# Block means of the values: one product over all columns of the array, or two over separate column groups

### Which function is being tuned?

```python
k_sum = k.reshape(B, H, nb, block, D).max(axis=3)
v_sum = v.reshape(B, H, nb, block, D).mean(axis=3)
scores_l = scale * np.matmul(q, k.transpose(0, 1, 3, 2))      # only |i - j| < 16 is kept
scores_s = scale * np.einsum('bhsd,bhnd->bhsn', q, k_sum) + np.log(block)
a = softmax(np.concatenate([scores_l_m, scores_s], axis=-1))
v_all = np.concatenate([v, v_sum], axis=2)
x = np.matmul(a, v_all)
...
x = moe(x)          # top-1 expert of 8, relu, 512 -> 1024 -> 512, 1536 tokens
out = moe2(x)       # mish, 512 -> 2048 -> 512
```

### What does the change do?

The one product of 128 stationary columns and 512 moving columns for each tile of v becomes two: the even heads (256 moving columns, taken as four runs of 64) with 32 stationary columns that land at partitions 32 to 63, and the odd heads likewise at partitions 96 to 127. `mean_w` shrinks from 128 to 32 columns a tile and is used by both. Both products write columns 0 to 255 of the bank, in different partitions, and the copies read there.

```diff
-        mean_w = sa("mean_w", [P, T, P])
+        mean_w = sa("mean_w", [P, T, BLOCK])
...
             r0 = odd * HALF + 2 * WINDOW
-            src = bank[r0:r0 + NSUM, at, :].rearrange("p (c n) -> p c n", c=NPAIR)[:, :, odd * D:(odd + 1) * D]
+            src = bank[r0:r0 + NSUM, at, 0:HG * D].rearrange("p (c d) -> p c d", c=NPAIR)
...
-            mw = mean_w[:, :, :].rearrange("p t (a n) -> p t a n", a=2)[:, :, :, 2 * WINDOW:2 * WINDOW + NSUM]
+            mw = mean_w[:, :, 0:NSUM]
...
             g.affine_select(out=mw, in_=mw, compare_op=ALU.is_ge, fill=0.0, base=0,
-                            pattern=[[P, T], [0, 2], [-BLOCK, NSUM]], channel_multiplier=1).then_inc(s["means_made"], 1)
+                            pattern=[[P, T], [-BLOCK, NSUM]], channel_multiplier=1).then_inc(s["means_made"], 1)
...
             g.affine_select(out=mw, in_=mw, compare_op=ALU.is_ge, fill=0.0, base=BLOCK - 1,
-                            pattern=[[-P, T], [0, 2], [BLOCK, NSUM]], channel_multiplier=-1).then_inc(s["means_made"], 1)
+                            pattern=[[-P, T], [BLOCK, NSUM]], channel_multiplier=-1).then_inc(s["means_made"], 1)
...
-                    last = pe.matmul(bank[:, at, :], mean_w[:, t, :], v_tile[:, b * T + t, :], start=(t == 0), stop=(t == T - 1))
+                    for odd in range(2):
+
+                        r0 = odd * HALF + 2 * WINDOW
+                        vt = v_tile[:, b * T + t, :].rearrange("p (c two d) -> p c two d", two=2, d=D)[:, :, odd]
+                        last = pe.matmul(bank[r0:r0 + BLOCK, at, 0:HG * D].rearrange("p (c d) -> p c d", c=NPAIR), mean_w[:, t, :], vt,
+                                         start=(t == 0), stop=(t == T - 1), tile_position=(0, r0))
                 last.then_inc(s["vsum_psum"], 1)
```

### What did one profiled run look like?

How to read it: one execution, slowest core, us unless ns; L and a number is a source line. 1 busy time by engine, 2 the same in 40 slices (tenths; PEclk the granted TensorE clock), 3 DMA queues, 4 the chain that set the end, 5 groups by cost and what they waited for, 6 DMA issues and landing times.

```text
span 614.9 us, 9245 instructions
## 1 busy us (share of the span) xinstructions
PE 561.6 (91%) x2965; PEld 462.2 (75%) x2966; DVE 420.4 (68%) x893; ACT 284.3 (46%) x567; POOL 61.3 (10%) x103
## 2 busy tenths in 40 slices
PE   5699999981679999999999999999899999999994
PEld 3388778881467888788888777778688888888883
DVE  6767666648685344623325799999978878888873
ACT  3466567653353224422314566555544444444441
POOL 4200000001440010000121000000110000200002
PEclk9899999995679999999999999999999999999998
DMA  9844312315777001100012233210010000100001
GB/s 196 187 105 98 95 36 70 105 52 197 250 159 285 17 17 34 18 17 17 17 34 69 69 102 104 82 55 2 17 52 1 1 0 0 59 9 0 0 1 68
DMA packets 57628, 41.45 MB, mean 67 GB/s; under 512 B 33408, under 2 KB 47744, under 8 KB 57600
## 3 DMA queue, kind: packets, MB, share of 16 engines
q1 hardware_dynamic: 52912, 34.23, 19.8%
q0 software_dynamic: 2464, 6.83, 3.8%
q10 hardware_dynamic: 2224, 0.04, 0.2%
HBM read 38.32 MB, written 6.30 MB: 73 GB/s over the span
## 4 chain that ended last, share of the span: by engine, by line
PE 66%; DVE 18%; ACT 6%; issue 5%; DMA 2%; DVEq 1%; POOL 1%; POOLq 0%; SPq 0%; ACTq 0%
PE bank L819 14%; PE bank L805 13%; PE bank L785 11%; PE bank L767 9%; PE bank L541 6%; PE bank L612 3%; DVE w_split_all L1362 2%; PE bank L586 2%; ACT act_l L1001 2%; DVE act_r L1349 2%; DVE g_split L1375 2%; DVE e_split L1261 2%; DVE act_e L1343 2%; PE bank L617 2%; ACT act_l L1003 2%
## 5 line engine op out<-in xcount | busy, mean ns | idle before, releaser
L819 PE MATMUL bank<-w_split_all,g_split 128*128 128x512 f32 x564 | 138.6, 395 | 2.3 <-ACT w_raw L1018 1.6
L805 PE MATMUL bank<-yT,w_split_all 128*128 (+1 forms) x576 | 139.0, 390 | 0.8 <-DVE w_split_all L1362 0.8
L819 PEld LDWEIGHTS bank<-w_split_all,g_split 128*128 128x128 f32 x564 | 105.4, 189 | 29.2 <-ACT g_split L1011 5.2
L805 PEld LDWEIGHTS bank<-yT,w_split_all 128*128 128x128 f32 x576 | 108.4, 188 | 24.0 <-issue 1.2
L767 PE MATMUL bank<-e_split,xT_slot 128*128 128x512 f32 x312 | 75.4, 399 | 0.8 <-ACT xT_slot L945 0.8
L785 PE MATMUL bank<-e_split,hT_slot 128*128 128x512 f32 x312 | 74.6, 395 | 0.0
L1307 DVE TENSOR_SCALAR h_slot<-bank 128x512 f32<-128x512 f32 x26 | 17.7, 689 | 80.7 <-PE bank L767 80.7
L767 PEld LDWEIGHTS bank<-e_split,xT_slot 128*128 128x128 f32 x312 | 60.2, 193 | 14.0 <-issue 1.2
L1001 ACT ACTIVATE act_l<-act_e,twos 128x512 f32<-128x512 f32 x48 | 34.8, 725 | 73.6 <-DVE act_e L1343 73.6
L785 PEld LDWEIGHTS bank<-e_split,hT_slot 128*128 128x128 f32 x312 | 58.0, 189 | 11.4
L995 ACT ACTIVATE act_e<-bank 128x512 f32<-128x512 f32 x48 | 28.6, 595 | 48.0 <-PE bank L805 48.0
(11 more groups left out here) (189 smaller groups left out, 738.3 us busy)
## 6 DMA issues: line engine op xcount, KB each, us to landing
e_raw<-in_moe_w_dram SPq DMA_DIRECT2D x32, 512.0 KB
w_raw<-in_moe_w_in_dram SPq DMA_DIRECT2D x16, 256.0 KB, 2.8
w_raw<-in_moe_w_out_dram SPq DMA_DIRECT2D x16, 256.0 KB, 3.0
k_raw<-in_k_dram SPq DMA_DIRECT2D x6, 512.0 KB, 6.3
q_raw<-in_q_dram SPq DMA_DIRECT2D x12, 256.0 KB, 3.1
v_tile<-in_v_dram SPq DMA_DIRECT2D x12, 256.0 KB, 4.8
x_store<-x_tile SPq DMA_DIRECT2D x12, 256.0 KB, 2.1
v_side<-v_tile SPq DMA_DIRECT2D x8, 80.0 KB, 3.0
```

The source lines that it names most:

```text
L805: last = pe.matmul(bank[:, HIDDEN_BANKS[f % 4], :], w_split(f)[:, wp, 0, c * P:(c + 1) * P], yT[:, yp, c, bass.ds(b * TB, TB)], start=(c = ...
L819: last = pe.matmul(bank[:, OUT0 + t, :], g_split[:, f % 2, gp, t * P:(t + 1) * P], w_split(f)[:, wp, 1, :], start=(f == 0 and gp == 0 and ...
```

### How long did it take before?

| | |
|---|---|
| median of 3 runs | 620.78 us (618.56 to 621.94) |
| profiled execution, its time | 616.7 us |
| profiled execution, its span | 614.9 us |
| TensorE matmul busy | 561.6 us (91%) |
| TensorE weight load busy | 462.2 us (75%) |
| VectorE busy | 420.4 us (68%) |
| ScalarE busy | 284.3 us (46%) |
| mean granted TensorE clock | 0.966 of full speed |

### Faster or slower?

New time over old: 0.9952, so close to no change.

| | before | after |
|---|---|---|
| median of 20 runs each | 620.12 us | 617.84 us |
| ratio to before | | 0.9952, 95% interval 0.9929 to 0.9975 |
| span of the profiled execution | 614.9 us | 611.3 us |
| TensorE matmul busy | 561.6 us | 557.6 us |
| mean granted TensorE clock | 0.966 | 0.964 |

The kernel is 0.4 to 0.5% faster: 3.0 us by the ratio, 1.6 to 4.4 us by its interval. The ratio leaves out two of the changed kernel's twenty runs (622.24 and 622.38 us), which count as slow; by the means of all twenty (620.08 and 617.63 us) it is 2.4 us.

A forecast was written before the change was run, and what follows sets the result against it. The prediction took TensorE as all but continuously busy from the second means to the end of attention. Their chain falls from 5.17 to 2.80 us, 2.4 us less, of which 2 us come off: 618.8 us, range 616.5 to 621.8.

The forecast's parts named there:

- Only the second means count: Value means: only the second making, 5.17 us of chain, sets the end; a shorter first product moves nothing.
- Overlap is what makes the gain: Second means: whether the column groups overlap decides; 24 records take 5.17 us again in a row, 2.80 us if overlapped.
- The form of the overlap: Second means: each matmul's second record runs with the next's first, as in score products; 13 x 0.215 = 2.80 us.
- The weights stay hidden: Second means: weight loads of 0.19 us, hidden under 0.431 us until now, are likeliest not to lengthen the narrow products.
- The forecast's way to be slower: Second means: loads unhidden, groups not overlapping; 24 records take 9.7 us, kernel 625.3 us; slower by over 0.5%: 0.07.
- What was taken off for doubt: Second means: chain loses 2.4 us, most of it survives to the end; 2 us taken off the time.

### Why was the prediction right?

The forecast was 618.8 us, a gain of 2 us, between 616.5 and 621.8; the kernel took 617.84 us, a ratio of 0.9952 to before (0.9929 to 0.9975). The main cause of the outcome: the products for even and odd heads run side by side on their two column groups. The means are made twice, once for each batch. The 24 records of the second making hold the chain of waits for 2.74 us, where the 12 wide ones held it for 5.17, and TensorE is the path there and, but for short waits, behind it, so 2.4 us are gone at the end. The ratio asks for 1.6 to 4.4 us; 2.4 lies within it, and it is what the means of all runs give.

**Only the second means count: right.** With the narrow products for batch 1 alone the ratio to the kernel before was 0.9960 (0.9941 to 0.9980), with those for batch 0 alone 1.0013 (0.9989 to 1.0038). The first time VectorE reaches the odd means 2.4 us after TensorE has finished with wide products (19.7 and 22.1 us), and 2.7 us after it with narrow ones (19.6 and 22.3).

**Overlap is what makes the gain: right.** Halving the columns and doubling the products gives nothing by itself: with both kinds of heads on one column group the same 24 records held the chain for 5.31 us. The Trainium skill says in "TensorE: Matmul & The Clock Gate", Part 3, that small matmuls placed on different tiles of the array, by columns too, run at the same time; this case agrees, with pairs of records 6 to 7 ns apart.

**The form of the overlap: wrong, and the size came out right by luck.** The forecast started from the score products of the kernel before, four matmuls of 184 columns that alternate between two halves of the rows. Their eight records hold the chain for 0.82 us, and it took this to mean that the second record of one matmul runs with the first of the next; so twelve narrow matmuls came to 13 steps of 0.215 us, 2.80 us. In the trace of the changed kernel two records start together from the first moment on. With one column group no two do, so a pair is a record for the even heads and one for the odd heads: first with first, then second with second. Twelve pairs have eleven steps between their starts, one of 0.240 us and ten of 0.216, 2.40 us in all; the last record's 0.38 us comes behind them, and the chain begins 0.07 us after the first start, when the product before has ended. That is 2.71 of the 2.74 us. The score products do the same. The eight records that hold the chain for 0.82 us start in four pairs, at 84.855 and 84.862, 85.115 and 85.122, 85.271 and 85.278, 85.427 and 85.434 us: three steps of 0.57 us in all, 0.32 us for the last record, less 0.07 at the start. So beyond one step for each pair there are 0.20 us in the score products and 0.15 in the means; the forecast had one more step there, 0.155 and 0.215 us. A single total, 0.82 us, fitted both readings; the starts of the records tell them apart.

**The weights stay hidden: right.** The forecast's way to be slower had each weight load in the open and the kernel at 625.3 us. The loads shrank from 190 to 110 ns with 32 stationary columns. Even one at a time, without a second group, the records start every 216 ns, which is 256 columns at 0.84 ns and no load beside it; only the first step of a sequence is 24 ns longer.

**What was taken off for doubt: a little too much.** The chain gave 2.43 us, and the forecast took 2; the times at the end can't tell these two apart, the traces up to the end of attention can. With the second means made five times over, the narrow kernel ended 12.6 us before the wide one (about 4 us either way), against 5 x 2.43 = 12.2 us. In the traces the two lie 12.6 us apart at the end of attention and again at the first gather of expert rows: up to there nothing takes up what the means give. From the first record of the second means to the reduction that ends attention:

| kernel | us | against before | by the chain of the means alone |
|---|---|---|---|
| before | 64.62 | | |
| changed | 62.09 | -2.53 | -2.43 |
| batch 1 alone | 62.83 | -1.80 | -2.43 |
| batch 0 alone | 64.62 | 0.00 | 0.00 |
| all even, then all odd | 63.83 | -0.79 | -0.69 |
| five times over, narrow | 72.89 | +8.26 | +7.93 |
| five times over, wide | 85.53 | +20.91 | +20.60 |

The 0.7 us lacking with batch 1 alone are the last eight logit records, which took 1.77 us in that execution and 1.04 in the kernel before, at a granted clock of 0.55 from 138 to 140 us.

**Left open:** whether the narrow first means cost a few tenths of a microsecond through the clock. With batch 0 alone the time was between 0.7 us less and 2.4 us more than before. TensorE idles more between the tiles of v (6.18 us busy from 12 to 20 us, 7.05 before) and the granted clock was 0.83 there, 1.00 before. But in three other executions with narrow first means it was 1.00 there too, with TensorE busy for 5.70 us or less; and from 28 to 34 us the clock was 0.82 in one execution and 0.50 in another with the same wide first means. So no run here can tell it.

### What carries over to other kernels?

A product that uses few of the stationary columns can be split over two column groups. Write the products of the two groups in turn, pair by pair: in turn all records were paired (2.74 us), group after group only four of each twelve (4.48 us). Count what it is worth by the steps between starts (here 0.216 us for 256 float32 columns), not by the duration of a record (0.379 us), and only for the places where TensorE is what the others wait for: of two equal makings of the means one was worth 2.4 us and the other nothing. When the gain is smaller than the spread of the runs (here 2.4 us against 6), repeat the piece five times in both forms, take enough runs of each (four left about 4 us of doubt), and read the distance in the traces between two fixed points, where it was 12.64 us.

### What did the runs show of the hardware that was not expected?

- Records on another column group start ahead of their place in the program. With all even products written before all odd ones, the odd group's first record started at 78.746 us, 5 ns behind the even group's ninth of twelve. The trace doesn't name a record's group; this is read from the steps between starts, and from the run with one column group, where no two records start together. The Trainium skill says in "TensorE: Matmul & The Clock Gate", Part 3, that matmuls start strictly in the order of the program; here the measurement, so read, differs.
- In these runs the overlap reached only that far: four of twelve records of each group were paired in that order (chain 4.48 us), all twelve when the groups alternate (2.74), none with one group (5.31).
- At the full granted clock a weight load of 32 columns takes 106 to 110 ns and one of 128 columns 186 to 192 ns, so a quarter of the columns doesn't make it a quarter of the time.
